# Attention behind a convolution on one core: a second buffer for the split tokens and another order of the steps

## The diff under test

A second pair of buffers holds split tokens (`z_hi`, `z_lo` indexed by `b % 2`). The tokens of batch b + 1 are split at i = 0, 1, 2 (high part, ScalarE) and i = 1, 2, 3 (low part, now VectorE in place of GpSimd) of the first pair. Value projections 0 and 1 of the next batch move to i = 5 of the first pair, the others and the query and key projections to other steps. Weighing moves from the end of the step to directly behind the scores. A turn's third group comes behind the step's first projection. VectorE inverts the sums ahead of that projection. The load of the tokens after next is issued earlier.

```diff
+    def turn_part(i, part):
+        groups = list(enumerate(turn_groups(i)))
+        return groups[2:] if part else groups[:2]
...
     def extras(t):
...
+        old = b - 1 if ep == 0 else b
+        out = [("out", old, c) for c in (((), (2,), (3,), (4,), (), (5,)) if ep == 0 else ((), (), (), (), (), (0, 1)))[i]]
+        out = out if old >= 0 else []
         if ep == 0:
-            qk = [("qk", b, 1, i)] if i < 4 else []
-            before = [("out", b - 1, {1: 2, 3: 3, 4: 4, 5: 5}[i])] if b > 0 and i in (1, 3, 4, 5) else []
-            return qk, before, []
-        if i == 5:
-            return [("out", b, 0)], [("out", b, 1)], []
-        if b + 1 == B:
-            return [], [], []
-        v = [("v", b + 1, c) for c in ((0, 1), (2,), (3,), (4,), (5,))[i]]
-        qk = [("qk", b + 1, 0, i - 1)] if i > 0 else []
-        return v[:1], v[1:] + qk, []
+            v = [("v", b + 1, c) for c in (0, 1)] if i == C - 1 and b + 1 < B else []
+            qk = [("qk", b, 1, n) for n in ((0,), (1,), (), (2,), (3,), ())[i]]
+        else:
+            v = [("v", b + 1, c) for c in ((2,), (3,), (4,), (5,), (), ())[i]] if b + 1 < B else []
+            qk = [("qk", b + 1, 0, n) for n in ((), (0,), (), (1,), (2,), (3,))[i]] if b + 1 < B else []
+        both = v + qk
+        return both[:1], both[1:], out
...
         weigh = [("o", (t - LAG_V) // 2)] if t >= LAG_V and t % 2 == 0 else []
-        rows.append((first, second, weigh + third))
+        row = first + second + third
+        rows.append((weigh, row[:1], row[1:]))
...
+        z_hi = inputs.z_hi, sb("z_hi", [P, FT, S], F32R)
+        z_lo = inputs.z_lo, sb("z_lo", [P, FT, S], F32R)
...
-                    if c == 2 and b + 2 < B:
+                    if c == 0 and b + 2 < B:
...
             for t in range(NT):
                 b, ep, i = place(t)
                 scale(t)
-                if ep == 0 and i >= C - 3 and b + 1 < B:
-                    split_z(b + 1, i - C + 3)
...
             for t in range(NT + LAG_V):
-                first, second, third = rows[t + 1]
+                weigh, first, second = rows[t + 1]
                 b, ep, i = place(t)
                 if t < NT:
                     exp(t)
+                for g in weigh:
+                    take(g)
+                if LAG <= t < NT + LAG:
+                    take_turned(t - LAG, 0)
                 for g in first:
                     take(g)
                 if LAG <= t < NT + LAG:
-                    take_turned(t - LAG)
+                    take_turned(t - LAG, 1)
+                for g in second:
+                    take(g)
                 if ("v", b + 1, C - 1) in first:
                     exp_gates(b + 1)
-                for g in second + third:
-                    take(g)
-                if t < NT and ep == 0 and i >= C - 3 and b + 1 < B:
-                    split_z(b + 1, i - C + 3)
+                if t < NT and ep == 0 and i < FT and b + 1 < B:
+                    split_z(b + 1, i)
...
+            def split_z(b, t):
+                if b >= 2 and t == 0:
+                    dve.wait_ge(x_psum, number[("qk", b - 2, 1, 3)] + 1)
+                dve.wait_ge(z_hi_ready, FT * b + t + 1)
+                V.tensor_tensor(z_lo[b % 2][:, t, :], z_t[:, t, :], z_hi[b % 2][:, t, :].bitcast(F32),
+                                ALU.subtract).then_inc(z_lo_ready, 1)
...
             for t in range(NT + LAG_V):
-                first, second, third = rows[t + 1]
+                weigh, first, second = rows[t + 1]
                 if t < NT:
                     row_max(t)
+                for g in weigh:
+                    take(g)
+                if LAG <= t < NT + LAG:
+                    take_turned(t - LAG, 0)
+                if t < NT:
+                    invert_sum(t)
                 for g in first:
                     take(g)
                 if LAG <= t < NT + LAG:
-                    take_turned(t - LAG)
-                if t < NT:
-                    invert_sum(t)
-                for g in second + third:
+                    take_turned(t - LAG, 1)
+                for g in second:
                     take(g)
+                b, ep, i = place(t)
+                if t < NT and ep == 0 and 1 <= i <= FT and b + 1 < B:
+                    split_z(b + 1, i - 1)
...
             for t in range(NT + LAG_V):
-                first, second, third = rows[t + 1]
+                weigh, first, second = rows[t + 1]
                 if t < NT:
                     scores(t)
+                for g in weigh:
+                    group(g)
+                if LAG <= t < NT + LAG:
+                    turn_a(t - LAG, 0)
                 for g in first:
                     group(g)
                 if LAG <= t < NT + LAG:
-                    turn_a(t - LAG)
-                for g in second + third:
+                    turn_a(t - LAG, 1)
+                for g in second:
                     group(g)
```

## The computation

```python
def _moe2_ref(x, w_gate, wq, wk, wv, wo):
    logits = x @ w_gate
    topk = np.argpartition(-logits, K, axis=-1)[..., :K]
    ...                          # w: softmax over the two best
    for e in range(E):
        q, k, v = x @ wq[e], x @ wk[e], x @ wv[e]
        scores = scale * (q @ k.transpose(0, 2, 1))
        scores = np.where(causal, -1000000000.0, scores)
        scores = scores - scores.max(-1, keepdims=True)
        a = np.exp(scores)
        a /= a.sum(-1, keepdims=True) + 1e-09
        ye = a @ v @ wo[e]
        for kk in range(K):
            mask = topk[:, :, kk] == e
            out += mask[..., None] * w[:, :, kk:kk + 1] * ye

def reference(**kwargs):
    attn_out = _attn_ref(...)    # a linear recurrence over the tokens
    x = _moe_ref(x=..., ...)     # two projections with a convolution and a gate between
    return _moe2_ref(x=x, ...)
```

## Where the time went without the edit

| | |
|---|---|
| median of 3 runs | 658.79 us (655.13 to 661.58) |
| profiled execution: time, span | 658.87 us, 657.0 us |
| busy: TensorE, its weight loads | 588.2 us (90%), 509.1 us (77%) |
| busy: VectorE, ScalarE, GpSimd | 417.8 us (64%), 356.6 us (54%), 115.3 us (18%) |
| mean granted TensorE clock | 0.961 |
| from 400 to 657 us: TensorE busy in stretches of 20 us | 14.16 to 19.65 us |

### Its profile

The page is one execution under the profiler, slowest core; times in us unless marked ns, Lnnn a source line. Parts: engine busy times, 40 slices in busy tenths (PEclk is TensorE's granted clock), DMA queues, the critical chain, the costliest instruction groups (busy, mean ns, idle before and its releaser), DMA issues. The chain is left out here.

```text
span 657.0 us, 11924 instructions
## 1 busy us (share of the span) xinstructions
PE 588.2 (90%) x4633; PEld 509.1 (77%) x4633; DVE 417.8 (64%) x750; ACT 356.6 (54%) x818; POOL 115.3 (18%) x150
## 2 busy tenths in 40 slices
PE   1878989998799999999999697898979997999887
PEld 0666867777799999999999695787768776877665
DVE  6689798986457567666677536256634653465663
ACT  2557467974556656656676236444444445444541
POOL 1312212201000000000000006322442225221331
PEclk9989798999799999999999898799989998999989
DMA  8449699743500210120030120002000200000101
GB/s 348 148 84 197 148 273 248 176 133 106 126 0 1 98 49 0 61 84 0 17 128 0 62 85 0 1 1 97 25 25 1 97 25 25 1 25 13 38 12 61
DMA packets 22263, 49.55 MB, mean 75 GB/s; under 512 B 6924, under 2 KB 14500, under 8 KB 21348
## 3 DMA queue, kind: packets, MB, share of 16 engines
q1 hardware_dynamic: 22212, 48.85, 25.4%
HBM read 34.69 MB, written 14.16 MB: 74 GB/s over the span
## 5 line engine op out<-in xcount | busy, mean ns | idle before, releaser
L1139 POOL TENSOR_SCALAR att_a<-att_a,att_rden,att_gate 128x128 f32<-128x128 f32 (+5 forms) x96 | 67.7, 715 | 398.8 <-DVE att_rden L1298 398.8
L1187 ACT ACTIVATE att_a<-att_ps,att_nmax 128x128 f32<-128x128 f32 (+5 forms) x96 | 60.0, 630 | 75.4 <-DVE att_nmax L1291 61.1
L73 PE MATMUL hid_ps<-hid_g_lo,hidw_w_hi 128*128 128x384 f32 x192 | 67.4, 351 | 6.5 <-DVE hid_g_lo L911 6.4
L901 DVE SCALAR_TENSOR_TENSOR hid_cv<-hid_h,hidw_conv_sb,hid_cv 128x768 f32<-128x768 f32 x64 | 65.0, 1015 | 4.7 <-ACT hid_cv L841 3.6
L73 PE MATMUL hid_ps<-hidw_x_lo,hidw_w_hi 128*128 128x384 f32 x192 | 64.6, 337 | 2.9 <-DVEq L248 1.9
L74 PE MATMUL hid_ps<-hid_g_hi,hidw_w_lo 128*128 128x384 f32 x192 | 66.3, 345 | 0.0
L75 PE MATMUL hid_ps<-hid_g_hi,hidw_w_hi 128*128 128x384 f32 x192 | 66.1, 344 | 0.0
L74 PE MATMUL hid_ps<-hidw_x_hi,hidw_w_lo 128*128 128x384 f32 x192 | 64.3, 335 | 0.0
L75 PE MATMUL hid_ps<-hidw_x_hi,hidw_w_hi 128*128 128x384 f32 x192 | 64.2, 335 | 0.0
L1291 DVE TENSOR_REDUCE att_nmax<-att_ps 128x1 f32<-128x128 f32 (+5 forms) x96 | 55.3, 617 | 8.6 <-PE att_ps L1395 7.2
L455 ACT ACTIVATE rec_a_t<-rec_ident,rec_bon 128x128 f32<-128x128 f32 x192 | 58.6, 390 | 0.7
(11 more groups left out here) (148 smaller groups left out, 1355.6 us busy)
## 6 DMA issues: line engine op xcount, KB each, us to landing
rec_kr<-in_kr_img SPq DMA_DIRECT2D x10, 576.0 KB, 10.1
rec_kr<-in_kr_img SPq DMA_DIRECT2D x3, 1536.0 KB, 9.3
rec_v_n<-in_v_img SPq DMA_DIRECT2D x8, 576.0 KB, 11.2
x_features<-rec_x_p SPq DMA_DIRECT2D x16, 288.0 KB, 10.2
hidw_x_t<-x_features SPq DMA_DIRECT2D x12, 384.0 KB, 5.2
z_features<-hid_z_t SPq DMA_DIRECT2D x4, 1152.0 KB, 5.2
raw<-z_features SPq DMA_DIRECT2D x12, 384.0 KB, 4.3
out_y<-att_o_sb SPq DMA_DIRECT2D x24, 192.0 KB, 1.9
```

The costliest lines, as they stand in the source:

```text
L73: nc.tensor.matmul(dst, xh, yl, start=start, stop=False, skip_group_check=True)
L901: V.scalar_tensor_tensor(out=cv[:, f % 2, :], in0=h[:, f % 2, 2 * side:2 * side + S], scalar=conv_sb[:, 2 * NF * side + f % NF:2 * NF * si ...
L1139: G.tensor_scalar(probs, probs, rden[:, t % STEPS, e:e + 1], gate[:, b % 2, 2 * ep + e, i:i + 1], ALU.mult, ALU.mult).then_inc(a_scaled, 1)
L1187: A.activation(a[:, t % NA, e, 0:n], ps[:, start:start + n], ACT.Exp, bias=nmax[:, t % STEPS, e:e + 1], accum_out=den[:, t % STEPS, e:e + ...
```

## Measured

Faster: a run takes 3.8% less time than it did.

| | before | after |
|---|---|---|
| median of 4 runs | 658.87 us (655.13 to 661.58) | 634.69 us (630.70 to 638.79) |
| ratio, 95% interval | | 0.9622 (0.9578 to 0.9666) |
| span of the profiled execution | 657.0 us | 637.1 us |
| attention: first to last matmul | 374.98 to 654.08: 279.1 us | 376.75 to 634.15: 257.4 us |

The kernel is 24.2 us faster. In the two traces attention is 21.7 us shorter; the stages before it, which the change doesn't touch, took 1.8 us longer in the second trace. In what follows "the stage" is attention from its first to its last matmul in a trace, which is one execution of each kernel, and "the second batch" is its twelve steps from the first score on: 68.16 us before, 61.4 us after.

A forecast was written before the change was run, and what follows sets the result against it. TensorE was taken to set attention's pace, with its idle time and clock falls to be won. About 20 us removed (6.3 tokens, 6.5 exponentials, 3 copies, 4 clock) less 6 given back made 14 us: 645 us, between 636 and 656.

The forecast's parts named there:

- the third turn group's term: Attention, TensorE: another group between the second and third turn group hides about 3 us of the waits for copies.
- the cost put on early weighing: Attention, TensorE: weighing directly behind the scores must wait for the step before's last copies, an estimated 3 us given back.
- The second buffer removes the 6.3 us that TensorE waited for tokens: Attention: splitting two to three steps before the first value projection needs it removes the 6.3 us wait for tokens' low part.
- Moved projections fill half of the waits for exponentials: Attention: two value projections and the last key projection, moved into steps where TensorE idles, take 6.5 of 13.4 us.
- The clock gives back 4 us: Attention, TensorE's granted clock: with the long idle times gone, about 4 of 8.8 us of clock loss return.
- VectorE's nine subtractions give back 3 us: Attention, VectorE: nine subtractions of about 0.96 us, 8.6 us in all; about 3 us reach the score, maximum and exponential chain.
- The strongest way to a slower kernel: Narrow steps: VectorE and ScalarE late, TensorE waits about 1 us at 24 weighings, clock falls stay; near 668 us, slower 0.07.

## Review

### Why the prediction was right in direction and too small

The main cause of the gain is the order of work within a step on TensorE: the third turn group behind a projection, and the weighing and two turn groups ahead of it. With these two alone, one token buffer and the old places of the projections, the kernel took 0.961 of the time before (0.953 to 0.970), the same as the whole change with 0.962 (0.958 to 0.967), and attention went from 279.1 to 260.2 us against 257.4. Buffers, early split and new places of the projections, without the order, gave 0.993.

Two steps of the prediction failed: the third turn group's term, which was right in kind and far too small, and the cost put on early weighing, which has the wrong sign. Forecast were 3 us won and 3 us lost. Put back one at a time in the changed kernel, the old place of the third group cost 9.0 us of attention and that of weighing 1.8 us. The two differences, 6.0 and 4.8 us, are together about the 10.2 us by which the forecast was short, if single parts may be added up; the errors of the other terms would then nearly cancel.

I had forecast 14 us from 20 removed and 6 given back, 645 us with a range of 636 to 656. It was 634.7 us, 24.2 faster. Step by step:

- *The second buffer removes the 6.3 us that TensorE waited for tokens.* The wait went, but with buffers and early split alone the kernel was only 5.0 us faster, since the wait for exponentials rose from 13.4 to 19.0 us: VectorE's subtractions of the tokens moved in front of row maxima that these exponentials need. I had summed waits as if each could be cut out by itself. In the new order no second buffer was needed against this wait: 2.5 us of ready work ahead of the projection covered it.
- *Moved projections fill half of the waits for exponentials, 6.5 us.* With buffers and new places that wait fell from 19.0 to 11.6 us, yet attention shortened by only 2.5 us more, from 276.3 to 273.7: other waits grew by 4.6 us, 2.9 of them put down to GpSimd and 1.4 to banks not yet emptied. In the whole change the wait for exponentials is 8.2 us, 5.2 less than before: a fair size, but reached only with the order.
- *Another group before the third turn group hides about 3 us of the waits for copies.* The mechanism was right and the term was mis-sized. Alone the late third group took 6.8 us off attention, and putting it back in the changed kernel cost 9.0 us there and 10.7 us in all. I took half of the 6.8 us of listed waits without a reason. No single wait was over 0.9 us, and the projection put before it takes 1.1 to 1.6 us, so all of it could be covered: 6.8 us became 1.2. The gain is larger than that, since putting the group back brought 5.2 us of listed waits and 3.8 us that the list doesn't show; what these are stays open.
- *The clock gives back 4 us.* It gave back 5.1 us (falls of 10.2 us before, 5.1 after), a fair size. But with buffers and early split alone it gave back 3.3 us, with the late third group alone nothing, and with early weighing on top 6.8 us: what it gives back depends on which waits go together, and that the forecast was near is partly luck.
- *VectorE's nine subtractions give back 3 us.* Their price was right, 0.95 to 0.99 us each for 0.96. In the old order one of them, ahead of the row maxima, delayed a score by 1.7 us in the second batch, and the waits for exponentials grew by 5.6 us. In the change these waits are shorter all the same. What VectorE in place of GpSimd costs there wasn't tried by itself.
- *Weighing directly behind the scores waits for the last copies, 3 us given back.* This has the wrong sign. TensorE's wait at weighing is 0.8 us after the change, once, and that for a bank. Putting weighing back at the end of the step cost 1.8 us of attention and 4.2 us in all, which is not clear of the noise. With one buffer and the old places early weighing was worth much more: on top of the late third group it took attention from 272.3 to 260.2 us. I looked at what weighing would wait for, and not at what would wait behind it: there exactly the projection whose tokens came late, 3.8 us, and with that wait went 6.8 of 10.2 us of clock loss. In the change the tokens come early: with the weighing back at the end of the step no wait for them is listed either, and so the gain by weighing is small there.
- *The strongest way to a slower kernel, 1 us of waiting at each of 24 weighings,* didn't come about: no listed wait at a weighing is for a copy of turned weights. That the projections and scores ahead of it leave the copies time was not tried by itself.

The worth of inverting the sums earlier stays open. Putting it back late in the changed kernel made attention about 2 us longer, but the whole kernel no slower against before (0.961). Adding it to the other two parts of the order, with one buffer and the old places, made attention 4.2 us longer, of which 3.4 us are the clock. With the inversion late, two buffers and the new places add nothing to third group and weighing (0.961 with and without them); with it early the ratio goes from 0.971 to 0.962 by them, with intervals that overlap (0.962 to 0.980, 0.958 to 0.967).

### What to carry to other kernels

Where one engine runs a fixed list and waits for late data, first look at what ready work stands behind the waiting group in the same step, and put it ahead: here two reorderings did what a second buffer, an earlier split and another engine were meant to do. A list of waits isn't a list of gains; removing a wait by giving other engines work lengthened the next one here from 13.4 to 19.0 us, while covering two kinds of wait with work that was there anyway left it at 13.0. A wait for a copy could be taken at full size, since the group put before it was longer than the longest single wait.

### What the runs showed of the hardware

Here a wait of 2.39 us cost 4.0 us, 1.7 times its length, the rest being the clock behind it. In the kernel before, the second batch's step with that wait took 11.2 us, and the same step with the wait covered 7.2. In the stretch behind it the granted clock was 0.78 over 5 us, a mix of its two levels, and with the wait covered 1.00 over that batch:

```profile
484.63:489.61 4.98, 4.98 (x37) 4.00 (x35) 0.93 (x3) 1.63 (x5) 0.88 (x2) 0.78 0.01 3
```

```profile
454.00:516.00 62.00, 59.10 (x468) 48.90 (x466) 35.84 (x92) 31.85 (x85) 22.48 (x28) 1.00 0.11 40
```

GpSimd's subtraction of a 128 x 768 slice took 1.83 us and VectorE's 0.95 to 0.99. The Trainium skill (Trainium Architecture — The Big Picture, "The five engines, in one table") calls GpSimd two times slower than VectorE at streaming elementwise work, and the trace agrees. The slower engine did as well here, since the kernel with GpSimd's split, the late third group and early weighing was as fast as the change.
